# An expert layer in slots of 64 rows on four column tiles, with single output and weight buffers

## The chip, the cores and the metric

The kernel runs on one core of a Trainium2 chip. The metric is device time in microseconds, a median over repeated runs. The core has five engines that work at once and meet through semaphores: TensorE (PE; its weight loads are listed apart as PEld), VectorE (DVE), ScalarE (ACT), GpSimd (POOL) and SyncE (SP), and 16 DMA engines. All arithmetic is in float32.

## The reference

Three layers run one after the other on 4 batches of 576 tokens: a windowed attention, a mixture of 4 attention experts, and a mixture of 8 feed-forward experts. The change lies in the third, and in the few lines of the second that write its input:

```python
def _moe2_ref(x, w_gate, w_local, w1, w2):        # x: 4 x 576 x 512, 8 experts, w1: 8 x 512 x 1024
    logits = np.einsum('bsd,de->bse', x, w_gate)
    local_gate = 1.0 / (1.0 + np.exp(-np.einsum('bsd,de->bse', x, w_local).squeeze(-1)))
    for b in range(B):
        prev_e = -1
        for s in range(S):
            fresh_e = int(np.argmax(logits[b, s]))
            e = fresh_e if s == 0 or local_gate[b, s] < 0.5 else prev_e
            prev_e = e
            p = softmax(logits[b, s])             # written out in the reference
            h = np.maximum(x[b, s] @ w1[e], 0.0)
            out[b, s] = p[e] * (h @ w2[e])
```

Every token goes to exactly one expert. For the reference's inputs the eight experts get 147, 198, 389, 382, 29, 250, 455 and 454 of the 2304 tokens (worked out with the reference itself).

## The kernel before

The rows of the second layer lie in memory in the tensor `mixture_rows`, one row of 512 numbers for each token. A routing stage (`dve_route`, with small matmuls on TensorE) counts the tokens of each expert, sorts them by expert and cuts each expert's list into **slots of 128 rows**; a slot belongs to one expert, and the last slot of an expert is filled up with void rows. There is room for 25 slots (`SLOTS`); the inputs fill 2, 2, 4, 3, 1, 2, 4 and 4 slots, 22 in all, a number that the loops read from a table (`tab_i`) at run time.

One slot `s` is worked on as follows.

- GpSimd gathers its 128 rows with one indirect DMA (`gather`, L624) into one of four buffers `x_all`; ScalarE copies them to `x_slot` (`copy_x`, L1809).
- TensorE turns the rows with four transposes (`turn_x`, L1320), and VectorE moves the result out of the accumulator memory (`move_x`, L2404).
- `hidden` (L1337): 32 matmuls of a 128x128 block of w1 (the stationary operand) against the turned rows (128 columns), in two halves. ScalarE applies the relu to each half (L1818).
- `output` (L1348): 8 matmuls of a 128x128 block of the hidden values against 512 columns of w2.
- VectorE scales the result by the rows' probabilities into one of two buffers (`move_out`, L2417), and GpSimd stores it with an indirect DMA (L639).

TensorE runs `hidden(s, first half)`, `output(s-1, second half)`, `turn_x(s+1)`, `hidden(s, second half)`, `output(s, first half)`. In the profile a matmul in float32 is two instructions on TensorE, each with its own weight load.

The weights of three experts lie in SBUF at a time. Each slot's w1 is copied to a fixed place `w1_fix` (`fix_w1`: half by VectorE, L1843, half by ScalarE, L1516); w2 is read where it lies, at an address from a register. When an expert's last slot is done, SP loads w1 and w2 of the expert three further on (L460, L463; 2 MB each). Registers are filled by loads from `tab_i` and from the table `ring` (L2394, L2396, L2407, L2414 on VectorE).

Of the kernel before, what the change touches and what calls it, by code (L numbers as in the profile page):

```python
# [12 lines left out]
I32 = mybir.dt.int32  # L13
ALU = mybir.AluOpType
ACT = mybir.ActivationFunctionType
AX = mybir.AxisListType
P = 128
# [35 lines left out]
SLOTS = (B * S + EF * (P - 1)) // P  # L53
NBUF = 3
LT = B * NT
HALF = F // 2
XBUF = 4
RING = XBUF * ((SLOTS + 1) // XBUF + 1)
TPW = (B * S) // P
# [12 lines left out]
def build(nc, q, k, v, w_gate, wq, wk, wv, wo, w_gate2, w_local, w1, w2, out, xs):  # L72
    with ExitStack() as ctx:
# [97 lines left out]
        low_hot = carve(stage_b, 0, LT, P)  # L171
        token_hot = carve(stage_b, LT * P, LT, SLOTS + 1)
        prob_hot = carve(stage_b, LT * (P + SLOTS + 1), LT, SLOTS)
        reach = carve(stage_b, LT * (P + 2 * SLOTS + 1), LT, SLOTS + 1)
# [8 lines left out]
        c_row = sb("c_row", [P, P])  # L183
# [11 lines left out]
        need_c = sb("need_c", [1, SLOTS + 1, EF])  # L195

        tab_i = sb("tab_i", [1, 5, SLOTS + 1], I32)
        tok = sb("tok", [P, SLOTS + 1])
        idx_f = sb("idx_f", [P, 2, SLOTS + 1])
        idx = sb("idx", [P, 2, SLOTS + 1], I32)  # L200
        idx_out = sb("idx_out", [P, SLOTS], I32)
        p_slot = sb("p_slot", [P, SLOTS])
        fold_sel = sb("fold_sel", [P, SLOTS + 1])
        rank_i = [sb(f"rank_i{i}", [P, LT], I32) for i in range(2)]
        fold = [pt[1][:, i * P:(i + 1) * P] for i in range(2)]

        x_slot = raw_all[:, 0:D]
        w1_fix = carve(stage_b, 0, NC, F)
        hidT = raw_all[:, D:D + F]
        y_ring = [raw_all[:, (1 + i) * D + F:(2 + i) * D + F] for i in range(2)]  # L210
        y_all = raw_all[:, D + F:3 * D + F].rearrange("x (i d) -> x i d", i=2)
        x_all = heads_out[:, 0:XBUF * D].rearrange("x (i d) -> x i d", i=XBUF)

        ring = sb("ring", [1, 4, RING], I32)
        xT = pt[0]
# [57 lines left out]
        reach_ready = sem("reach_ready")  # L273
        rank_ready = sem("rank_ready")
        prob_step = sem("prob_step")
# [16 lines left out]
        xT_done = sem("xT_done")  # L292
# [3 lines left out]
        h_moved = [sem(f"h_moved{i}") for i in range(2)]  # L296
# [3 lines left out]
        out_stored = [sem(f"out_stored{i}") for i in range(2)]  # L300

        FOLD = 4
        FW = P // FOLD
        HOT = 2 * FOLD
# [93 lines left out]
        def last_slot(eng):  # L398
            return eng.value_load(tab_i[0:1, 4, 1:2], min_val=EF - 1, max_val=SLOTS - 1)
# [88 lines left out]
        def _(pool):  # L488
# [45 lines left out]
            fill(idx_f[:, :, SLOTS:], 0.0)  # L534
            fill(idx[:, 0, SLOTS:], 0)
# [9 lines left out]
            ramp(ring[0:1, 0, :], [[0, RING // XBUF], [1, XBUF]])  # L545
            ramp(ring[0:1, 1, :], [[0, RING // 2], [1, 2]])
            ramp(ring[0:1, 2, :], [[16, RING // 2], [0, 2]])
            fill(ring[0:1, 2, 0:2], 16)
            ramp(ring[0:1, 3, 1:RING - 1], [[16, RING // 2 - 1], [0, 2]])
            fill(ring[0:1, 3, 0:3], 16)  # L550
            ramp(c_row[:, :], [[1, P]])
            ramp(c_slot[:, :], [[P, SLOTS + 1]])
            ramp(c_fill[:, :], [[P, TPW]])
# [3 lines left out]
            for t in range(NT):  # L557
                ramp(tok_v[:, :, t], [[S, B]], T0[t] + 1, 1)
# [5 lines left out]
            fill(fold_sel[:, :], 0.0)  # L564
            for g in range(FOLD):
                select(fold_sel[:, :], [[-1, SLOTS + 1]], -g * FW, 1, ALU.not_equal, 1.0)
# [26 lines left out]
            for a in range(B):  # L593
# [10 lines left out]
                else:  # L604
# [8 lines left out]
            pool.wait_ge(rank_ready, 1)  # L613
            pool.wait_ge(reach_ready, 1)
            pool.tensor_tensor(token_hot, reach, c_token[:, :].unsqueeze(2).broadcast_to([P, LT, SLOTS + 1]), ALU.mult
                               ).then_inc(token_hot_ready, 1)
            pool.wait_ge(row_ready, 1)

            def gather(s):
                if s >= 2:  # L620
                    pool.wait_ge(x_gathered, 16 * (s - 1))
# [1844 lines left out]
```

## Time and profile before

| | us |
|---|---|
| median of 3 runs | 695.61 (694.68 to 696.04) |
| profiled execution, first to last instruction | 694.3 |
| TensorE busy in it | 682.3 (98%) |
| VectorE, ScalarE, GpSimd busy in it | 303.3, 285.6, 98.8 |

The profiled execution has only its span, 694.3 us; the median of the runs is 1.3 us above it, and runs differ from each other by up to 1.4 us. A matmul's row gives its whole latency, and matmuls overlap: the mean duration of one is more than the distance to the next, which the chain of waits or a row with a count shows.

### The profile page before, as it was taken

The numbers are of one execution on the slowest core, as the hardware profiler recorded it, in microseconds if no ns is written. First come the engines' busy times: TensorE is split into PE (matmuls) and PEld (weight loads), VectorE is DVE, ScalarE is ACT, GpSimd is POOL, SyncE is SP. The second block draws the span as 40 slices with busy tenths as digits, with TensorE's granted clock in tenths as the row PEclk, the third lists the DMA queues.
The fourth block names the chain that finished last, engine by engine and source line by source line (L and its number), as shares of the span: only waits on it lengthen the run. The fifth ranks groups of instructions, "written<-read, shape, count | busy, mean of one in ns | idle before, by whom it ended". The sixth has DMA issues, their size and how long they took to land.

```text
span 694.3 us, 15450 instructions
## 1 busy us (share of the span) xinstructions
PE 682.3 (98%) x5169; PEld 507.5 (73%) x5170; DVE 303.3 (44%) x915; ACT 285.6 (41%) x865; POOL 98.8 (14%) x140
## 2 busy tenths in 40 slices
PE   9999999999999999999989999999999999999997
PEld 7988867787777777775647777767777677776774
DVE  5845997178943898236476111211112111121111
ACT  4844796258853688325512222232222322223220
POOL 3410001000100001000033111221112111121113
PEclk9999999999999999999999999999999999999999
DMA  8794128232362114100153161710612760001001
GB/s 181 164 223 111 41 58 224 59 69 61 92 186 66 35 28 138 59 0 33 39 218 114 41 240 52 265 60 30 242 46 74 271 248 30 31 30 53 31 30 39
DMA packets 86787, 69.59 MB, mean 100 GB/s; under 512 B 69166, under 2 KB 69694, under 8 KB 86736
## 3 DMA queue, kind: packets, MB, share of 16 engines
q1 hardware_dynamic: 79136, 44.73, 22.9%
q0 software_dynamic: 7600, 24.19, 10.5%
q8 instruction: 31, 0.51, 0.3%
q14 instruction: 20, 0.16, 0.1%
HBM read 118.12 MB, written 11.27 MB: 186 GB/s over the span
## 4 chain that ended last, share of the span: by engine, by line
PE 97%; DVE 2%; issue 1%; DMA 1%; POOL 0%; ACT 0%; DVEq 0%; POOLq 0%
PE bank L1337 23%; PE bank L1348 22%; PE bank L826 9%; PE bank L822 5%; PE bank L747 5%; PE bank L920 5%; PE bank L905 4%; PE bank L787 4%; PE bank L876 4%; PE bank L847 3%; PE bank L760 3%; PE bank L718 2%; PE bank L725 2%; PE bank L1320 1%; PE bank L714 1%; PE bank L852 1%
## 5 line engine op out<-in xcount | busy, mean ns | idle before, releaser
L1337 PEld LDWEIGHTS bank<-pt,stage_b 128*128 128x128 f32 x1344 | 155.0, 192 | 10.0 <-issue 10.0
L1348 PE MATMUL bank<-w_all,raw_all 128*128 x352 | 158.2, 592 | 0.0
L1337 PE MATMUL bank<-pt,stage_b 128*128 128x128 f32 x1344 | 156.9, 275 | 0.0
L1818 ACT ACTIVATE raw_all<-bank 128x512 f32<-128x512 f32 x44 | 26.3, 597 | 213.6 <-PE bank L1337 213.6
L1348 PEld LDWEIGHTS bank<-w_all,raw_all 128*128 128x128 f32 x352 | 63.6, 191 | 63.6 <-issue 63.6
L2417 DVE TENSOR_SCALAR raw_all<-bank,p_slot 128x512 f32 x21 | 15.8, 751 | 208.6 <-PE bank L1348 208.6
L639 POOL DMA_INDIRECT out_dram<-raw_all,idx_out x25 | 37.6, 1505 | 246.5 <-DVE raw_all L2417 229.6
L826 PE MATMUL bank<-stage_b,w_all 128*128 128x288 f32 x256 | 68.5, 413 | 0.1
L1527 ACT ACTIVATE pr<-sm,negmax_a 96x80 f32<-96x80 f32 (+1 forms) x168 | 59.7, 359 | 0.7 <-DVE negmax_a L1870 0.6
L826 PEld LDWEIGHTS bank<-stage_b,w_all 128*128 128x128 f32 x256 | 46.4, 190 | 12.3 <-issue 1.0
L1516 ACT COPY w_sb<-bank 128x256 f32<-128x256 f32 (+5 forms) x93 | 38.0, 422 | 26.0 <-PE bank L876 24.5
L1516 ACT COPY stage_b<-w_sb 128x2048 f32 x21 | 39.9, 1898 | 19.9 <-issue 18.7
L747 PE MATMUL bank<-kT,qT 128*96 128x80 f32 (+1 forms) x336 | 41.6, 260 | 0.0
L747 PEld LDWEIGHTS bank<-kT,qT 128*96 128x96 f32 (+1 forms) x336 | 38.0, 177 | 3.8 <-issue 2.3
L822 PE MATMUL bank<-w_all,stage_b 128*128 128x260 f32 (+1 forms) x192 | 38.9, 388 | 0.0
L920 PE MATMUL bank<-w_all,OT 128*128 128x512 f32 (+1 forms) x96 | 36.0, 542 | 0.2
L1843 DVE COPY stage_b<-w_sb 128x2048 f32 x21 | 25.8, 1228 | 23.7 <-issue 21.3
L876 PE MATMUL bank<-ident,heads_out 128*128 128x128 f32 (+1 forms) x180 | 31.8, 280 | 0.7 <-ACT w_sb L1516 0.7
L1527 ACT ACTIVATION_READ_ACCUMULATOR pr<-sm,negmax_a 96x1 f32 (+1 forms) x168 | 32.1, 191 | 0.0
L822 PEld LDWEIGHTS bank<-w_all,stage_b 128*128 128x128 f32 (+1 forms) x192 | 27.6, 172 | 5.5 <-issue 0.3
L599 POOL COPY stage_b<-w_sb 128x576 f32<-128x576 f32 x8 | 5.7, 708 | 181.7 <-PE bank L826 131.8
L905 PE MATMUL bank<-w_sb,V 128*64 128x128 f32 (+2 forms) x480 | 31.5, 263 | 0.0
(231 smaller groups left out, 883.5 us busy)
## 6 DMA issues: line engine op xcount, KB each, us to landing
w_sb<-in_moe_w_dram SPq DMA_DIRECT2D x19, 2048.0 KB
w_all<-in_moe_w_dram SPq DMA_DIRECT2D x19, 2048.0 KB
w_sb<-in_moe_w_dram POOLq DMA_DIRECT2D x12, 512.0 KB, 5.0
w_all<-in_moe_w_dram POOLq DMA_DIRECT2D x12, 512.0 KB, 4.6
mixture_rows<-y_sb SPq DMA_DIRECT2D x16, 256.0 KB, 2.1
raw_all<-in_q_dram SPq DMA_DIRECT2D x28, 144.0 KB
raw_all<-in_k_dram SPq DMA_DIRECT2D x28, 144.0 KB
v_dil<-in_v_dram SPq DMA_DIRECT2D x42, 80.0 KB, 3.5
```

What stands on the lines that cost most here:

```text
L639: pool.indirect_dma_start(out=rows, out_offset=bass.IndirectOffsetOnAxis(ap=idx_out[:, s:s + 1], axis=0), in_=y_ring[s % 2], in_offset=Non ...
L747: last = pe.matmul(scores_bank(b, G)[0:M, m * nk:(m + 1) * nk], qT[s][:, blk * M:(blk + 1) * M], kT[s][:, k0:k0 + nk], start=True, stop=True)
L787: last = pe.matmul(OA[h * DH:(h + 1) * DH, m * nq:(m + 1) * nq], vt[:, h, :], pt[G % 2][0:nk, m * M + h * nq:m * M + (h + 1) * nq], start= ...
L822: last = pe.matmul(to[r:r + TILE[x], 0:VW], XT[:, c, T0[x]:T0[x] + TILE[x]], wv_sb[:, c, :], start=(c == 0), stop=(c == NC - 1))
L826: last = pe.matmul(to[:, 0:PCOLS], w[:, c, x * P:(x + 1) * P], XT[:, c, half * PCOLS:(half + 1) * PCOLS], start=(c == 0), stop=(c == NC - 1))
L876: last = pe.transpose(turned_bank(m, h)[0:TILE[kb], n * P:(n + 1) * P], rows[c % len(rows)][:, T0[kb]:T0[kb] + TILE[kb]], ident[:, :])
L905: last = pe.matmul(to[h * DH:(h + 1) * DH, 0:nq], V[0:nk, kb, e * DH:(e + 1) * DH], ptm[0:nk, w % 2, c0:c0 + nq], start=(kb == 0), stop=(k ...
L920: last = pe.matmul(X[r:r + nq, 0:n], OT[:, p, T0[t]:T0[t] + nq], wo_sb[:, p, c0:c0 + n], start=(p == 0), stop=(p == PAIR_E - 1))
L1337: last = pe.matmul(ps[half][:, f * P:(f + 1) * P], w1_sb[:, 0, c * F + at:c * F + at + P] if buf is None else w1_fix[:, c, at:at + P], xT[ ...
L1348: last = pe.matmul(ps[5], hidT[:, half * HALF + n * P:half * HALF + (n + 1) * P], w2_sb[:, bass.ds(buf, 1), half, n * D:(n + 1) * D].rearr ...
L1516: return nc.scalar.copy(o, i)
L1527: last = nc.scalar.activation(pr4[G % 4][0:M, m * nk:(m + 1) * nk], sm4[G % 4][0:M, m * nk:(m + 1) * nk], ACT.Exp, bias=negmax[G % 4][0:M, ...
```

## The change

Seven edits that belong together.

1. Slots have 64 rows (`SLOT`), and there is room for 43. The inputs fill 3, 4, 7, 6, 1, 4, 8 and 8 of them, 41 in all. A slot's rows stand as two units of 32.
2. The roles in the matmul are exchanged. In `hidden` the stationary operand is 32 rows of the slot (32 columns of the array), the moving one 256 columns of w1, and four such matmuls write to four groups of 32 partitions, that is, they use four column tiles of the array; 32 matmuls a slot. `output` has 32 matmuls of the same shape.
3. TensorE's transposes go. Rows are stored in `mixture_rows` in an order of columns (`pe_out`) in which four pieces of 128 numbers, gathered to four groups of 32 partitions, are turned by VectorE in blocks of 32x32 (`turn_x`); the hidden values too (`turn_hid`). A slot takes two gathers.
4. w2 is copied to a fixed place as well (`fix_w2`), and TensorE's loop holds no register load.
5. VectorE's order in the loop begins with the copy of w2, then the eviction (`move_out`) and the turn that the next `output` waits for.
6. There is one output buffer, `y_slot`, with another for the last slot.
7. The table `token_hot` is made by VectorE in place of GpSimd, the index of rows comes out of one matmul and one instruction, and later parts of the routing tables are made between the first slots.

```diff
+SLOT, UNIT = 64, 32
+PIECES_X = P // UNIT
+SLOTS = (B * S + EF * (SLOT - 1)) // SLOT
...
+                for u in range(2):
+                    pool.indirect_dma_start(out=x_all[:, s % XBUF, u * P:(u + 1) * P], out_offset=None, in_=pieces_of_rows,
+                                            in_offset=bass.IndirectOffsetOnAxis(ap=idx[:, s, u:u + 1], axis=0)
+                                            ).then_inc(x_first if s == 0 else x_gathered, 16)
...
             for p in range(PAIR_E):
+                by_piece = wo_sb[:, p, :].rearrange("x (b c l) -> x c b l", b=NC, c=PIECES_X)
...
+            def hidden(s, w):
+                if isinstance(s, int):
+                    pe.wait_ge(ffw_first, PIECES * 16)
+                pe.wait_ge(xT_moved, s + 1)
+                if w is w1_fix:
+                    pe.wait_ge(h_moved, s)
+                x = xT[0 if w is w1_fix else 1]
                 for c in range(NC):
+                    if w is w1_fix and c % 2 == 0:
+                        pe.wait_ge(w1_fixed[c // 2], s)
+                    by_piece = w[:, c, :].rearrange("x (b j l) -> x j b l", b=NF, j=PIECES_X)
+                    for u in range(2):
+                        for j in range(PIECES_X):
+                            last = pe.matmul(ps[u][j * UNIT:(j + 1) * UNIT, 0:F // PIECES_X].rearrange("x (b l) -> x b l", b=NF),
+                                             x[:, (u * NC + c) * UNIT:(u * NC + c + 1) * UNIT], by_piece[:, j],
+                                             start=(c == 0), stop=(c == NC - 1))
+                    if c % 2 == 1:
+                        last.then_inc(h_done[c // 2], 1)
+
+            def output(s, w):
+
+                if w is w2_fix:
                     pe.wait_ge(ff_moved, s)
+                pe.wait_ge(hidT_moved, s + 1)
+                for n in range(NF):
+                    if w is w2_fix and n % 4 == 0:
+                        pe.wait_ge(w2_fixed[n // 4], s)
+                    for u in range(2):
+                        for h in range(2):
+                            j = 2 * u + h
+                            last = pe.matmul(ps[5][j * UNIT:(j + 1) * UNIT, 0:DW],
+                                             hidT[:, (u * NF + n) * UNIT:(u * NF + n + 1) * UNIT],
+                                             w[:, n, h * DW:(h + 1) * DW], start=(n == 0), stop=(n == NF - 1))
+                    if n == 3:
+                        last.then_inc(ff_half, 1)
+                last.then_inc(ff_done, 1)
...
+        def fix_w2(copy, buf, half):
+            copy(w2_fix[:, 4 * half:4 * half + 4, :].rearrange("p c d -> p (c d)"),
+                 w2_sb[:, bass.ds(buf, 1), half, :].rearrange("p o n -> p (o n)")).then_inc(w2_fixed[half], 1)
...
+            act.wait_ge(ffw_first, PIECES * 16 * 2)
+            fix_w1(act_copy, buf, 1)
+            copy_x(2)
+            relu(0)
...
+            with act.Fori(NBUF - 1, end1) as s:
+                buf = buffer_of(act, s)
+                act.wait_ge(ff_done, s)
+                fix_w2(act_copy, buf, 1)
+                next_slot(s + 1)
...
+            tt(reach, along(r1[0][:, :], SLOTS + 1), over(c_slot[:, :], LT), ALU.is_ge)
+            v_.tensor_tensor(token_hot, reach, along(c_token[:, :], SLOTS + 1), ALU.mult).then_inc(token_hot_ready, 1)
...
+            with dve.Fori(NBUF - 2, end2) as s:
+                buf = buffer_of(dve, s + 1)
+                dve.wait_ge(ff_half, s + 1)
+                fix_w2(dve_copy, buf, 0)
+                dve.wait_ge(out_stored, 16 * s)
                 dve.wait_ge(ff_done, s + 1)
+                move_out(s, y_slot, ff_moved)
+                turn_hid(s + 1)
+                next_slot(s + 2)
```

How the rows of instructions stand. TensorE in the loop over slots, before: `bank<-pt,stage_b` are the matmuls of `hidden`, `bank<-w_all,raw_all` those of `output`, `bank<-ident,raw_all` the transposes, `TENSOR_LOAD` fills a register.

```order
L1355 TENSOR_LOAD tab_i
L1355 ISA x3
...
L1330 ISA [waits xT_moved]
L1330 TENSOR_LOAD tab_i
...
L1337 MATMUL bank<-pt,stage_b 128x128 [waits w1_fixed0,ffw_loaded]
L1337 MATMUL bank<-pt,stage_b 128x128 x15
L1348 ISA [waits h_moved1]
L1348 MATMUL bank<-w_all,raw_all 128x512
...
L1320 MATMUL bank<-ident,raw_all 128x128 [waits x_copied]
L1320 MATMUL bank<-ident,raw_all 128x128 x3
```

The same loop in the changed kernel: `bank<-raw_all,qT` is `hidden`, `bank<-stage_b,kT` is `output`.

```order
L1340 MATMUL bank<-raw_all,qT 32x256 [waits w1_fixed0,h_moved,xT_moved]
L1340 MATMUL bank<-raw_all,qT 32x256 x15
L1340 MATMUL bank<-raw_all,qT 32x256 [waits w1_fixed1]
L1349 REGISTER_ALU
L1357 MATMUL bank<-stage_b,kT 32x256 [waits w2_fixed0,hidT_moved,ff_moved]
L1357 MATMUL bank<-stage_b,kT 32x256 x15
L1357 MATMUL bank<-stage_b,kT 32x256 [waits w2_fixed1]
L1371 COMPARE_AND_BRANCH
```

The transposes and the register loads are gone from TensorE; what it waits for now includes `hidT_moved` and `w2_fixed`. VectorE in its loop, before (`stage_b<-w_sb` is `fix_w1`, `pt<-bank` is `move_x`, `raw_all<-bank,p_slot` is `move_out`):

```order
L2394 ISA [waits h_done0]
L2394 TENSOR_LOAD tab_i
...
L1843 COPY stage_b<-w_sb 128x4x512
...
L2404 COPY pt<-bank 128x512 [waits h_done1,xT_done]
...
L2414 ISA [waits out_stored0]
...
L2417 ISA [waits ff_done,out_stored1]
L2417 REGISTER_ALU
L2417 TENSOR_SCALAR raw_all<-bank,p_slot 128x512
```

And in the changed kernel (`stage_b<-w_all` is `fix_w2`, `sm<-bank,p_slot` is `move_out`, `kT<-kT` is `turn_hid`, `raw_all<-w_sb` is `fix_w1`, `qT<-qT` is `turn_x`):

```order
L1866 ISA [waits ff_half]
L1866 COPY stage_b<-w_all 128x2048
...
L2449 ISA [waits ff_done,out_stored]
L2449 TENSOR_SCALAR sm<-bank,p_slot 128x256
...
L2445 STREAM_TRANSPOSE kT<-kT 128x512 [waits h_moved]
...
L1866 ISA [waits h_done0,x_copied]
L1866 COPY raw_all<-w_sb 128x2048
L2441 STREAM_TRANSPOSE qT<-qT 128x256 [waits h_done1]
```

VectorE has five instructions on data for each slot of 64 rows where it had three for each slot of 128, and `move_out` waits for the store of the slot before.

## Rows read from the trace of the kernel before

**Rows 1.** The page's head and the busy time of each engine.
```profile
span 694.3 us, 15450 instructions
PE 682.3 (98%) x5169; PEld 507.5 (73%) x5170; DVE 303.3 (44%) x915; ACT 285.6 (41%) x865; POOL 98.8 (14%) x140
```

**Rows 2.** Groups, 360 to 694 us, TensorE: line, tiles, count | busy us, mean ns | idle.
```profile
L1348 PE MATMUL bank<-w_all,raw_all 128*128 x352 | 158.2, 592 | 0.0
L1337 PE MATMUL bank<-pt,stage_b 128*128 128x128 f32 x1344 | 156.9, 275 | 0.0
L1320 PE MATMUL bank<-ident,raw_all 128*128 128x128 f32 x88 | 13.2, 273 | 0.0
```

**Rows 3.** The chain of waits: start us, us, what held it.
```profile
371.17 3.82 PE bank L1337 x32
...
678.92 3.57 PE bank L1337 x32
682.50 6.88 PE bank L1348 x16
691.13 0.98 POOL out_dram L639
```

**Rows 4.** Timeline of SP: start us, us, issue of an expert's w1.
```profile
404.28 0.41 SPq L460 DMA_DIRECT2D w_sb<-in_moe_w_dram  x1
...
433.19 0.39 SPq L460 DMA_DIRECT2D w_sb<-in_moe_w_dram  x1
...
534.36 0.39 SPq L460 DMA_DIRECT2D w_sb<-in_moe_w_dram  x1
```

**Rows 5.** Timeline of TensorE: two stretches on column tiles: start us, us, tiles, count.
```profile
342.07 1.09 PE L905 MATMUL bank<-w_sb,V 128*64 128x128 f32 x16
...
367.13 1.29 PE L1304 MATMUL bank<-stage_b 128*25 128x128 f32 x40 [0.27 <-DVE stage_b L2302]
```

**Rows 6.** Groups by shape, 352 to 354 us, TensorE: the last tile of `pe_out`.
```profile
L920 PE MATMUL bank<-w_all,OT 128*64 128x256 f32 x8 | 1.1, 392 | 0.0
```

**Rows 7.** Groups, 360 to 694 us, of the engines beside TensorE.
```profile
L1516 ACT COPY stage_b<-w_sb 128x2048 f32 x21 | 39.9, 1898 | 19.9 <-issue 18.7 <-DMA w_sb<-in_moe_w_dram 1.0
L639 POOL DMA_INDIRECT out_dram<-raw_all,idx_out x25 | 37.6, 1505 | 246.5 <-DVE raw_all L2417 229.6 <-DVEq L2436 11.5 <-DVE raw_all L2441 4.5
...
L1818 ACT ACTIVATE raw_all<-bank 128x512 f32<-128x512 f32 x44 | 26.3, 597 | 213.6 <-PE bank L1337 213.6
L1843 DVE COPY stage_b<-w_sb 128x2048 f32 x21 | 25.8, 1228 | 23.7 <-issue 21.3 <-DMA w_sb<-in_moe_w_dram 1.2 <-DMA w_all<-in_moe_w_dram 1.2
...
L2417 DVE TENSOR_SCALAR raw_all<-bank,p_slot 128x512 f32 x21 | 15.8, 751 | 208.6 <-PE bank L1348 208.6
```

**Rows 8.** Timeline of VectorE: a copy that follows two register loads.
```profile
579.55 1.23 DVE L1843 COPY stage_b<-w_sb 128x2048 f32 x1 [1.15 <-issue]
```

**Rows 9.** The line of the output stores (L639): all 25 of them.
```profile
DMA to landing us min/median/max: 2.1/3.4/7.2
```

**Rows 10.** DMA issues, 428 to 446 us: a store beside a weight load; median us to landing.
```profile
out_dram<-raw_all,idx_out POOLq DMA_INDIRECT x1, 7.0
```

**Rows 11.** Timeline of the end of the routing and the first gathers.
```profile
358.43 0.70 DVE L2278 TENSOR_TENSOR stage_b<-r,c_slot 128x520 f32<-128x520 f32 x1
...
359.92 3.87 DVE L2288 TENSOR_TENSOR stage_b<-c_row,r 128x1024 f32<-128x1024 f32 x3 [0.15 <-DVE r L2283]
...
366.07 1.25 POOL L624 DMA_INDIRECT heads_out<-mixture_rows,idx  x1 [5.10 <-DVE idx L2298]
367.62 0.97 POOL L624 DMA_INDIRECT heads_out<-mixture_rows,idx  x1 [0.30 <-issue]
...
371.77 0.62 ACT L1809 COPY raw_all<-heads_out 128x512 f32<-128x512 f32 x1 [3.02 <-DMA heads_out<-mixture_rows,idx]
```

**Rows 12.** Stretches: length, TensorE busy (instructions), granted clock, DMA share, GB/s.
```profile
348.00:350.00 2.00, 2.00 (x4) 0.54 0.00 0
...
360.00:362.00 2.00, 0.55 (x2) 1.00 1.03 420
```

More of the change, by code:

```diff
@@ L1303, in _ @@
                 r, g = divmod(t, FOLD)
-                last = pe.matmul(ps[6][g * FW:g * FW + SLOTS, 0:P], prob_hot[:, t, :], low_hot[:, t, :],
+                last = pe.matmul(ps[6][g * FW:g * FW + SLOTS, 0:SLOT], prob_hot[:, t, :], low_hot[:, t, :],
                                  start=(r == 0), stop=(t + FOLD >= LT))
@@ L1342, in output @@
-            def output(s, half, buf, first=False):
-                pe.wait_ge(h_moved[half], s + 1)
-                if half == 0 and not first:
-                    pe.wait_ge(ff_moved, s)
-                for n in range(4):
-                    last = pe.matmul(ps[5], hidT[:, half * HALF + n * P:half * HALF + (n + 1) * P],
-                                     w2_sb[:, bass.ds(buf, 1), half, n * D:(n + 1) * D].rearrange("p o n -> p (o n)"),
-                                     start=(half == 0 and n == 0), stop=(half == 1 and n == 3))
-                if half == 1:
-                    last.then_inc(ff_done, 1)
@@ L1375, in _ @@
+            hidden(0, w1_sb[:, 0, :].rearrange("x (c f) -> x c f", c=NC))
+            hidden(1, w1_fix)
+            output(0, w2_sb[:, 0].rearrange("x a (c d) -> x (a c) d", d=D))
+            hidden(2, w1_fix)
+            output(1, w2_fix)
             pe.wait_ge(table_ready, 1)
@@ L1814, in _ @@
             act.wait_ge(buffers_ready, 1)
-            def relu(s, half):
-                act.wait_ge(h_done[half], s + 1)
-                nc.scalar.activation(hidT[:, half * HALF:(half + 1) * HALF], ps[half], ACT.Relu).then_inc(h_moved[half], 1)
-            def first_slots(s, copied=False):
-                if not copied:
-                    copy_x(s + 1)
-                for half in range(2):
-                    relu(s, half)
-                fix_w1(act, act_copy, s + 1, 1)
-            first_slots(0, True)
@@ L1827, in _ @@
-            first_slots(1)
-            act.wait_ge(table_ready, 1)
-            used = slots_used(act)
-            end = last_slot(act)
-            with act.Fori(2, end) as s:
-                first_slots(s)
-            copy_x(used)
-            for half in range(2):
-                relu(end, half)
-            act.wait_ge(xT_done, used + 1)
-            act.sem_inc(x_copied, 1)
-            with act.Fori(used, SLOTS + 1):
+            buf = buffer_of(act, 1)
+            act.wait_ge(ffw_first, PIECES * 16 * 2)
@@ L1839, in _ @@
+            act.wait_ge(ff_done, end)
+            fix_w2(act_copy, buf, 1)
+            used = slots_used(act)
+            act.wait_ge(x_copied, used)
+            with act.Fori(used, SLOTS):
                 act.sem_inc(x_copied, 1)
@@ L2420, in slot, with turn_x @@
[L2420 to L2436 removed]
+            def turn_x(s):
+                nc.vector.transpose(xT[0], x_slot).then_inc(xT_moved, 1)
```

455 lines of the change are left out of this document (240 added, 215 removed).

## The prediction

> **What bounds the kernel now.** I began with the page's busy times, to see which engine leaves no room: TensorE is busy in 98% of the span, and no other engine in more than 44% [rows 1]. Busy time alone doesn't show a bound, so the chain of waits came next. From 371.17 us, the first matmul of `hidden`, to 682.50 + 6.88 = 689.38 us, the end of the last `output`, it stays on TensorE, in steps that come back from slot to slot; only behind that does GpSimd's last store stand on it [rows 3]. The groups of that stretch give the number of slots: 88 transposes are 4 a slot, so 22 [rows 2]. A slot of 128 rows takes (689.38 - 371.17) / 22 = 14.46 us. The helpers mostly wait for TensorE: ScalarE's relu 213.6 us, VectorE's eviction 208.6 us [rows 7]. So the expert stage costs 318.2 of 694.3 us, and what counts is TensorE's time for a slot, times the number of slots, and whether the helpers keep up with it.
>
> **TensorE in the new slots.** An instruction on 128 columns follows the one before after 3.57 / 32 = 0.1116 us, one on 512 columns after 6.88 / 16 = 0.430 us [rows 3]. On the line through both, 256 columns take 0.1116 + (0.430 - 0.1116) / 3 = 0.218 us. A slot has 64 matmuls of two instructions, 128 in all. One after another they would take 27.9 us, on four tiles side by side a quarter, 32 x 0.218 = 6.97 us. Do four tiles really run side by side? The routing in the kernel before does this with `prob_hot`: 40 instructions of 128 columns on four tiles take 1.29 us, of which the last one's own latency is about 0.27, where one after another they would take 40 x 0.1116 = 4.47 us [rows 5]. If the latency counts once, 1.02 us lie between the first start and the last, which is ten rounds of four at the usual distance. On two tiles, 16 instructions take 1.09 us, again eight rounds of 0.11 and a latency [rows 5]. I therefore take the full factor of four; the upper bound is that no round overlaps the one before, at the 0.392 us that an instruction on 256 columns lasts by itself [rows 6], 12.5 us a slot.
>
> **How many slots.** The expert counts 147, 198, 389, 382, 29, 250, 455 and 454 fill 22 slots of 128 rows and 41 of 64. That the run has this routing shows in SP's weight loads: they follow each other by 28.9 us and 101.2 us, which is 2 and 7 slots of 14.46 us, as the second, and the third with the fourth, need [rows 4]. The stage becomes 41 x 6.97 = 285.8 us in place of 318.2: **-32.4 us**. Two thirds of it are void rows (2816 rows become 2624, at 14.46 / 128 us each 21.7 us), the rest is that transposes and gaps between the steps go: 128 rows now cost 13.94 us and not 14.46.
>
> **Whether VectorE and ScalarE keep up in 6.97 us.** VectorE has two copies of 1.23 us [rows 7], an eviction of half the size (0.4 to 0.5 us, from 0.751), and two turns in blocks, of 256 and 512 columns. No row shows a turn on VectorE. From below it is a copy between SBUF tiles, 0.31 us for 512 columns (a quarter of 1.23); from above I allow two passes at the eviction's speed, 1.5 us. I take 0.6 us, near the eviction's row, and 0.35 us for the small one. That gives 3.9 us, and with two register loads of some 0.6 us (two loads and an instruction that overlaps them leave a gap of 1.15 us [rows 8]) 5.1 us; with the upper bounds 6.4 us. The Trainium skill ("VectorE: DVE Perf Modes", section "The three transpose paths") gives 311 ns for 128x128 in bf16; four and two times that would be an estimated 1.2 and 0.6 us, and VectorE would be at 4.8 us plus loads; no run here shows it. ScalarE has two copies of 1.90 us, one relu of 0.60 and a copy of x of about 0.4 [rows 7], 4.8 us; three loads of 0.6 us lie partly under its copies, at worst 6.6 us. Both are under 6.97 us. Order matters as much as sums: after the end of an `output`, VectorE evicts (0.5 us) and turns the hidden values (0.6 us), and TensorE, which in the meantime runs the next `hidden` for 3.5 us, wants them at its end; 2 us are left. The other hand-overs have more. Steady state costs **0**; if helpers were late by half a microsecond in every slot, it would be +20 us.
>
> **The single output buffer.** `move_out` waits for the store of the slot before. Its loop is eviction 0.45, about 0.85 until GpSimd starts, and the landing, 3.4 us in the middle [rows 9]: 4.7 us, under 6.97. Beside a weight load a store landed after 7.0 us [rows 10], which makes 8.3 us. The 2 us left above take the first such store, a second one stalls TensorE by about 1.3 us. There are five weight loads, at 2 MB and 2 MB each about 12 us long, so 0 to 6.5 us; I take **+1.5 us**. GpSimd's own three issues, 0.97 + 0.97 + 1.5 us and 0.3 between them [rows 7, 11], are 4.3 us a slot and fit.
>
> **The routing and the start.** VectorE makes `token_hot` itself and its tables are wider: 880 elements for 520. At 1.35 ns each [rows 11] the comparison grows by 0.5 us, and `token_hot` adds 1.2. `low_hot` halves, -1.9 us of 3.87 [rows 11]; two short instructions before the index go, -0.4. So the gathers begin some 0.6 us earlier. Slot 0 needs two gathers, +1.3 us; the transposes on TensorE and their copy become one turn, -1.0 us. The start moves by **-0.3 us**, to 370.9. But the first slots are tight. The second slot's gather is now the third and fourth issue, from 368.0 us; in the kernel before the second issue, at 367.62, let ScalarE go on at 371.77, 4.15 us later [rows 11], so it lands near 373.5, in time for the second `hidden` at 374.4. The third slot's gather waits for that landing and lands about 5 us later, near 378.6, and ScalarE copies its rows ahead of the first relu. Relu and turn end near 380.1, where TensorE would have been ready at 377.9: **+2.5 us** with some smaller waits; 0 if gathers land faster, 5 at most. TensorE idles for about 2 us before its first `hidden`. The granted clock fell to 0.54 (half speed, 1.2 GHz) at 348 us, with TensorE busy throughout, but held 1.00 from 360 to 362 us with TensorE busy for 0.55 us [rows 12]; I take the nearer row, 0, and keep 3.5 us (one `hidden` at half speed) for the range.
>
> **The end.** The last `output` follows the one before without a `hidden` between, so TensorE waits for the eviction and turn, +1.3 us; the last eviction is half as long, -0.3: **+1.0 us**. The edit of `pe_out` only changes the order in which w is read, and GpSimd's constants are made at the start, where it has room (14% busy [rows 1]): 0, and 1 us at most either way.
>
> **The sum.** 694.3 - 32.4 - 0.3 + 2.5 + 1.0 + 1.5 = 666.6 us for the profiled execution. The median of the runs lies 1.3 us above that execution's span, so 667.9, rounded **668 us**, 4% less than 695.61.
>
> **Rivals.**
> 1. *Helpers late in each slot.* VectorE or ScalarE, at 5 to 6.6 us in sequence, are late by half a microsecond, each time. For it speaks that five hand-overs in a slot of half the length take the place of three; against it the 2 us of room. 41 x 0.5 = 20 us: 688 us.
> 2. *The single output buffer is the bound (slower).* If the stores land in about 7 us all the time, as beside a weight load [rows 10], because 41 x 3 small indirect transfers crowd the queues, then the loop of 8.3 us sets the slot: 41 x 8.3 = 340 us for 318.2, and with start and end 721 us. It decides from 318.2 / 41 = 7.76 us a slot, a landing of 6.45 us. Against it: the median of 3.4 us [rows 9], at half the bytes now.
> 3. *Tiles overlap in part (slower).* Over 128 instructions with 256 columns that are read in pieces of 32, four tiles might not keep the pace that 40 instructions showed. It turns slower from 7.76 / 32 = 0.242 us a round, 11% over 0.218; at the bound of 0.392 [rows 6] it is 514 us for 318.2, so 894 us. The Trainium skill ("TensorE: Matmul & The Clock Gate", section "Measured speedup vs the span model") lists 3.07 for four tiles in one case; by that a slot would be an estimated 9.1 us, and the kernel near 753 us. The trace doesn't agree: its row gives close to four once the latency is counted once [rows 5].
> 4. *The change doesn't do what it says: all 43 slots are run.* 2 x 6.97 = +14 us: 682 us. The loops end at a number from the table, as before, and 22 of 25 were run [rows 2].
>
> **How the numbers follow.** The forecast has 0.78, with its own range from 661 (no waits at the start and beside loads) to 680 (the upper ends of start, clock and loads: 2.5 + 3.5 + 5 more). Rival 1 has 0.11, rival 2 0.04, rival 3 0.05, rival 4 0.02. The range that should hold the time 8 times in 10 is 660 to 688, which takes in rivals 1 and 4 and leaves out 2 and 3 and a little on each side. What the measurement of this kernel can tell from no change is about 0.2%, 1.4 us. Faster: the forecast and rivals 1 and 4, 0.90, with some kept for causes that I don't see. Same: 0.01. Slower: 0.09.
>
> **What would show it.** In the profile after: rounds of four instructions 0.218 us apart in `hidden` and `output`, and slots 6.97 us apart on the chain; 41 of them by count; a first `hidden` near 371 us; a wait of about 2 us on the first `output`, released by VectorE's turn; waits of VectorE for stores only beside weight loads. Wrong would be: an idle time of TensorE in most slots (rivals 1 and 2, told apart by whether VectorE waits for a DMA), or longer rounds without idle time (rival 3).

## The result, and the profile after

The changed kernel takes 671.83 us (median of four runs); the kernel before took 695.43 beside it. The ratio is 0.9653, with a 95% interval from 0.9636 to 0.967: 3.5% faster, where 4% (668 us) was forecast. (One of the four runs, 742.38 us at a granted clock of 0.849, was disturbed and is left out of the ratio; the others are 670.0, 671.61 and 672.04.) The profiled execution is the one of 670.0 us.

The head of its page, beside [rows 1]:

```profile
span 668.3 us, 23282 instructions
PE 650.3 (97%) x8569; PEld 479.2 (72%) x8569; DVE 403.9 (60%) x1049; ACT 396.8 (59%) x940; POOL 221.1 (33%) x225
```

TensorE is still the bound, with more and shorter instructions; the helpers are busier, but none is near full. The groups of the expert stage on TensorE, 370 to 669 us, answer to [rows 2] (tiles, shape, count | busy us, mean ns | idle before):

```profile
L1340 PE MATMUL bank<-raw_all,qT 128*32 128x256 f32 x2560 | 147.9, 382 | 3.5 <-ACT kT L1812 3.5
L1357 PE MATMUL bank<-stage_b,kT 128*32 128x256 f32 x2560 | 146.5, 379 | 3.0 <-DVE kT L2445 1.4 <-DVE sm L2449 1.1 <-issue 0.4
```

2560 / 64 = 40 slots, and slot 0, which reads its weights in place, has rows of its own: 41, as counted. The transposes of [rows 2] are gone. Nearly all idle time of the stage is five waits, which the view of waits lists (total us, times, longest):

```profile
PE bank L1340 <- ACT kT L1812: 3.5, 1, 3.5
PE bank L1357 <- DVE kT L2445: 1.4, 1, 1.4
PE bank L1340 <- DVE qT L2452: 1.3, 1, 1.3
PE bank L1357 <- DVE sm L2449: 1.1, 1, 1.1
PE bank L1357 <- issue: 0.4, 1, 0.4
```

Each happens once, so none belongs to the steady state (the loop's repeating slots). The chain of waits, beside [rows 3], shows where they lie (start us, us, what held it; L1340 is `hidden`, L1357 `output`, L1806 `copy_x`, L1812 `relu`):

```profile
375.05 2.59 DMA qT<-mixture_rows,idx
377.66 0.29 ACT qT L1806
...
377.97 0.60 ACT kT L1812
...
378.81 5.04 PE bank L1340 x64
...
392.77 4.83 DMA out_dram<-sm,idx_out
...
398.95 3.66 PE bank L1357 x64
402.61 3.45 PE bank L1340 x64
406.07 3.45 PE bank L1357 x64
...
660.46 3.71 PE bank L1357 x64
...
665.56 0.98 POOL out_dram L646
```

From 402.61 us on `hidden` and `output` follow each other every 3.453 us: 64 instructions in 16 rounds of four, 0.2158 us a round, 6.906 us a slot. The 31 us from the first `hidden` to there are another matter. `hidden(1)`, the second slot's, starts at 378.81, after the third gather has landed, `copy_x(2)` has read it, and only then `relu(0)` has run. The timeline of TensorE shows what follows (start us, us of all its instructions):

```profile
371.66 3.66 PE L1340 MATMUL bank<-w_sb,qT 128*32 128x256 f32 x64 [1.28 <-DVE qT L2452]
378.81 5.00 PE L1340 MATMUL bank<-raw_all,qT 128*32 128x256 f32 x64 [3.49 <-ACT kT L1812]
383.63 3.64 PE L1357 MATMUL bank<-w_all,kT 128*32 128x256 f32 x64
```

`hidden(1)` takes 5.00 us where `hidden(0)`, also 64 instructions and also with the latency of its last one, takes 3.66; from its start to the next step's it is 4.82 us in place of 3.45. Its clock fell behind the wait. The granted clock by stretches (length, busy us of TensorE, weight loads, VectorE, ScalarE, GpSimd, then the clock, DMA share, GB/s):

```profile
377.00:379.00 2.00, 0.18 (x4) 0.22 (x8) 0.41 (x1) 0.90 (x2) 0.94 (x1) 0.79 0.02 6
379.00:381.00 2.00, 2.00 (x24) 0.98 (x22) 0.30 (x1) 0.00 (x0) 0.95 (x1) 0.50 0.20 66
381.00:383.00 2.00, 2.00 (x39) 1.19 (x34) 0.67 (x1) 0.00 (x0) 0.35 (x1) 0.85 0.03 8
```

0.50 is 1.2 GHz in place of 2.4. And `output(2)`, at 398.95, waits for an eviction that waits for the first store, which lands late because it is issued late.

Where the 26.0 us between the two spans (694.3 and 668.3) came from, against the terms of the prediction:

| term | predicted | measured |
|---|---|---|
| stage: 41 slots for 22 | -32.4 | 41 x 6.906 - 318.2 = -35.1 |
| start of the first `hidden` (371.17 before) | -0.3 | 371.66: +0.5 |
| waits of the first slots | +2.5 | 402.61 - 371.66 - 7 x 3.453 = +6.8 |
| store beside loads, small waits after 402.61 | +1.5 | +1.0 |
| end | +1.0 | +0.9 |
| sum | -27.7 | -25.9 |

Of the 6.8 us of the first slots, 3.5 are the wait at `hidden(1)`, 1.4 the clock behind it (4.82 - 3.45) and 1.1 the wait for the first store; 0.8 are small hand-overs. The sum is right within 2 us because two mis-sized terms, of opposite sign, cancel in part. The experiments are on the larger one, and on the three rivals that spoke of the steady state.

### The profile page after: what moved, and what is told of

Same layout as the page of the kernel before. It is cut to its first block, busy times and chain, and to the rows that moved or that the text cites. A ratio compares the mean times of both kernels' runs of the same rounds, so it can differ in the third digit from the quotient of the medians.

```text
span 668.3 us, 23282 instructions
## 1 busy us (share of the span) xinstructions
PE 650.3 (97%) x8569; PEld 479.2 (72%) x8569; DVE 403.9 (60%) x1049; ACT 396.8 (59%) x940; POOL 221.1 (33%) x225
## 4 chain that ended last, share of the span: by engine, by line
PE 93%; DVE 3%; DMA 1%; issue 1%; POOL 1%; ACT 0%; DVEq 0%; POOLq 0%
PE bank L1357 20%; PE bank L1340 20%; PE bank L832 10%; PE bank L828 5%; PE bank L753 5%; PE bank L927 5%; PE bank L911 4%; PE bank L793 4%; PE bank L882 4%; PE bank L853 3%; PE bank L766 3%; PE bank L724 2%; PE bank L731 2%; PE bank L720 1%; PE bank L858 1%; PE bank L946 1%
## 5 line engine op out<-in xcount | busy, mean ns | idle before, releaser
L1340 PE MATMUL bank<-raw_all,qT 128*32 128x256 f32 x2560 | 147.9, 382 | 3.5 <-ACT kT L1812 3.5
L1357 PE MATMUL bank<-stage_b,kT 128*32 128x256 f32 x2560 | 146.5, 379 | 3.0 <-DVE kT L2445 1.4
L633 POOL DMA_INDIRECT qT<-mixture_rows,idx x86 | 131.1, 1525 | 48.0 <-issue 21.3
L1340 PEld LDWEIGHTS bank<-raw_all,qT 128*32 128x32 f32 x2560 | 100.0, 111 | 43.5 <-issue 5.2
L1357 PEld LDWEIGHTS bank<-stage_b,kT 128*32 128x32 f32 x2560 | 99.4, 110 | 42.5 <-DVE sm L2449 2.4
L1510 ACT COPY stage_b<-w_all 128x2048 f32 x40 | 76.0, 1901 | 36.1 <-PE bank L1357 36.1
L1510 ACT COPY raw_all<-w_sb 128x2048 f32 x40 | 76.1, 1903 | 11.1 <-PE bank L1340 5.5
L646 POOL DMA_INDIRECT out_dram<-sm,idx_out x43 | 54.6, 1269 | 73.6 <-DVE sm L2449 40.2
L1866 DVE COPY stage_b<-w_all 128x2048 f32 x40 | 49.1, 1228 | 48.7 <-PE bank L1357 48.6
L1866 DVE COPY raw_all<-w_sb 128x2048 f32 x40 | 49.3, 1234 | 36.3 <-ACT qT L1806 32.4
L1510 ACT COPY w_sb<-bank 128x256 f32<-128x256 f32 (+5 forms) x93 | 38.0, 422 | 26.0 <-PE bank L882 24.5
L1812 ACT ACTIVATE kT<-bank 128x512 f32<-128x512 f32 x41 | 24.5, 598 | 47.8 <-PE bank L1340 44.3
L2449 DVE TENSOR_SCALAR sm<-bank,p_slot 128x256 f32<-128x256 f32 x41 | 19.8, 484 | 39.9 <-DMA out_dram<-sm,idx_out 20.1
```

Of the source, the lines that this page charges most:

```text
L633: pool.indirect_dma_start(out=x_all[:, s % XBUF, u * P:(u + 1) * P], out_offset=None, in_=pieces_of_rows, in_offset=bass.IndirectOffsetOnA ...
L646: pool.indirect_dma_start(out=halves, out_offset=bass.IndirectOffsetOnAxis(ap=idx_out[:, s:s + 1], axis=0), in_=y_slot if s + 1 < SLOTS el ...
L1340: last = pe.matmul(ps[u][j * UNIT:(j + 1) * UNIT, 0:F // PIECES_X].rearrange("x (b l) -> x b l", b=NF), x[:, (u * NC + c) * UNIT:(u * NC + ...
L1357: last = pe.matmul(ps[5][j * UNIT:(j + 1) * UNIT, 0:DW], hidT[:, (u * NF + n) * UNIT:(u * NF + n + 1) * UNIT], w[:, n, h * DW:(h + 1) * DW ...
L1510: return nc.scalar.copy(o, i)
L1866: return nc.vector.tensor_copy(o, i)
```

## The experiments

The second runs of the changed kernel itself are the base.

> The changed kernel as it is, as the base for the runs beside it: 671.8 us as in its first runs (670.0 to 672.0). The kernel before 695.4. Nothing is tested by it.

669.26 us, from 666.67 to 672.81 in six runs, ratio to before 0.9628 [0.96, 0.9657]. The spread has a form: three executions at a granted clock of 1.000 (spans 664.9 to 665.8) and three at 0.993 or 0.994 (669.0 to 671.1). The profiled one is of the first kind. It has the same wait at `hidden(1)`, 3.36 us, but the clock holds behind it, and `hidden(1)` takes 3.66 us:

```profile
377.00:379.00 2.00, 1.53 (x29) 1.15 (x33) 0.71 (x1) 0.21 (x1) 1.44 (x2) 1.00 0.12 33
379.00:381.00 2.00, 2.00 (x44) 1.47 (x40) 1.23 (x1) 0.00 (x0) 0.00 (x0) 1.00 0.16 41
```

So the same idle time lets the clock fall in some executions and not in others. The two profiles differ by 2.5 us in span: 1.2 us stand ahead of the first `hidden` (370.45 for 371.66; only the first profile has a low clock at 348 us), and 1.4 in `hidden(1)`.

**One edit: the relu first** (e1)

```diff
-            copy_x(2)
             relu(0)
+            copy_x(2)
```

> One edit to the changed kernel: at the start of the slots ScalarE does relu(0) first and copy_x(2) after it. Theory: the 3.49 us that hidden(1) waits is relu(0) standing behind copy_x(2), which waits for the third gather (landed at 377.66); with relu(0) first hidden(1) starts right behind hidden(0), so TensorE has no such gap and its granted clock does not fall to 0.50 behind it (another 1.59 us). 3.5 to 5.1 us fewer: 666.7 to 668.3 us against 671.8. Rival A: the gather sets the pace anyway (x of slot 2 is needed by hidden(2)), the wait only moves to hidden(2) or to the first output: 0 to 1 us fewer. Rival B: the clock falls all the same, since it fell for the small work of the routing before the first slot and not for the gap: 3.5 us fewer and the 5.04 us phase stays.

668.32 us beside 669.26: 0.9 us less, with overlapping intervals (0.9592 [0.957, 0.9614]). The theory named the queue rightly and its length wrongly. The wait at `hidden(1)` goes from 3.4 to 1.64 us, and no execution is at a clock of 0.995 or less, but it does not vanish. ScalarE in the changed kernel, and in this one (start us, us, line, operation; L1510 is the copy of w1), shows why:

```profile
373.56 0.41 ACT L1806 COPY qT<-qT 128x256 f32<-128x256 f32 x1 [4.59 <-DMA qT<-mixture_rows,idx]
374.45 1.90 ACT L1510 COPY raw_all<-w_sb 128x2048 f32 x1 [0.48 <-issue]
377.66 0.40 ACT L1806 COPY qT<-qT 128x256 f32<-128x256 f32 x1 [1.31 <-DMA qT<-mixture_rows,idx]
377.97 0.59 ACT L1812 ACTIVATE kT<-bank 128x512 f32<-128x512 f32 x1
```

```profile
373.17 0.41 ACT L1806 COPY qT<-qT 128x256 f32<-128x256 f32 x1 [4.60 <-DMA qT<-mixture_rows,idx]
374.05 1.90 ACT L1510 COPY raw_all<-w_sb 128x2048 f32 x1 [0.48 <-issue]
375.85 0.59 ACT L1812 ACTIVATE kT<-bank 128x512 f32<-128x512 f32 x1
```

Behind `copy_x(2)` stands a second obstacle: the copy of w1, 1.90 us, itself behind `copy_x(1)` and the second gather. `relu(0)` moves up by 2.1 us (1.9 counted from `hidden(0)`), not by 3.5. What it gained is partly given back: TensorE in this execution waits three times for an eviction that waits for a store, once at the first store and twice beside the weight load issued at 534.24 us:

```profile
395.77 3.66 PE L1357 MATMUL bank<-stage_b,kT 128*32 128x256 f32 x64 [1.10 <-DVE sm L2449]
542.43 3.66 PE L1357 MATMUL bank<-stage_b,kT 128*32 128x256 f32 x64 [1.32 <-DVE sm L2449]
550.62 3.66 PE L1357 MATMUL bank<-stage_b,kT 128*32 128x256 f32 x64 [1.08 <-DVE sm L2449]
```

The prediction's term for the single buffer (0 to 6.5, taken as 1.5) is of this kind and this place: it gave one stall of about 1.3 us to the second store beside a load. Here one load brings two, of 1.32 and 1.08 us, and the other loads none.

**Two output buffers** (e3)

```diff
-        y_slot, y_last = sm[0][:, 0:DW], sm[0][:, DW:2 * DW]
+        y_all = carve(sm[0], 0, 2, DW)
+        y_last = sm[1][:, 0:DW]
...
-                dve.wait_ge(out_stored, 16 * s)
+                    dve.wait_ge(out_stored[0], 16 * (s // 2))
+                    dve.wait_ge(out_stored[1], 16 * (r // 2))
```

(r is s - 1; the store of slot s raises out_stored[s % 2].)

> One edit to the changed kernel: two output buffers in place of one, each with its own semaphore of stored rows; VectorE waits for the store of two slots back (for the last two slots as before). Theory: VectorE's 20.1 us of waits for the landing of a store (11 slots) goes, but hardly any of it stood before TensorE: only the 1.08 us at output(2) and 0.42 us beside a weight load; 1.0 to 1.5 us fewer, 670.3 to 670.8 against 671.8. Rival: the waits of VectorE are paid for by TensorE in parts that the chain does not name: up to 20 us fewer, clearly below 668. Other side: the two waits and the register arithmetic on every slot cost VectorE more than they free: 671.8 or more.

666.58 us beside 669.26, 0.9582 [0.9568, 0.9597]: 2.7 us less, more than the theory's 1.5 and far from the rival's 20. VectorE's waits before the eviction (390 to 668 us; with the edit `move_out` is L2453 and `output` L1359):

```profile
DVE sm L2453 <- PE bank L1359: 24.6, 33, 3.9
DVE sm L2453 <- DMA out_dram<-sm,idx_out: 3.9, 6, 0.7
```

The waits for a store go from 20.1 to 3.9 us (in the changed kernel 11 waits, 3.0 at the longest), and TensorE no longer waits for an eviction at all; the 20 us had indeed stood beside its work, but for 1.5 to 3.5 us in the executions profiled (1.1 + 0.4 in the changed kernel's, 3.5 in e1's). The theory had read its size from the one profile, at the low end of that.

**Two neighbours on one column tile** (e2), **and four** (e8)

In the changed order two instructions (the two of one matmul) go to a tile, then two to the next. Here four do, and then eight:

```diff
-                    for u in range(2):
-                        for j in range(PIECES_X):
+                    for j in range(PIECES_X):
+                        for u in range(2):
```

> One edit to the changed kernel: in hidden the two units of a column tile stand side by side (loops c, tile, unit in place of c, unit, tile), so that two neighbouring instructions write the same column tile and the next tile's come behind them. The same 64 instructions and bytes. Theory: instructions start in their order, and one that needs a tile still in use holds all behind it back; so two of the same tile take one after the other, and only the tiles of neighbouring pairs overlap: of each eight instructions four starts are held by 0.216 us, 0.86 us for eight in place of 0.43, hidden 6.9 in place of 3.45 us, 41 slots x 3.45 = 141 us more, about 813 us. Rival: the queue starts whatever tile is free, or the stream has a fixed 0.054 us for each instruction whatever its tile: hidden stays at 3.45 us and the time at 671.8.

670.78 us (0.9636 [0.962, 0.9653]): the same as the changed kernel. The theory falls: with four in a row to one tile, `hidden` keeps its distance of 3.45 us. So the order was taken further:

```diff
-                for c in range(NC):
...
+                for half in range(2):
+                    for j in range(PIECES_X):
+                        for u, c in ((u, c) for u in range(2) for c in range(2 * half, 2 * half + 2)):
```

> As the kernel with neighbours on one column tile in hidden, but further: eight instructions in a row go to the same column tile (half of the depth, both units), then eight to the next. Four in a row had cost nothing (hidden 3.45 us). Theory A: an instruction is queued ahead for its tile only over a few places; with eight in a row the other tiles run dry, and hidden takes up to 0.216 x 64 = 13.8 us if nothing overlaps, 7 to 12 us if tiles overlap where the groups meet: 41 x 3.5 to 8.5 us, 815 to 1020 us. Theory B: the order of tiles doesn't matter to the stream: hidden stays at 3.45 us, 667 to 672 us.

816.26 us, 1.1738 [1.1719, 1.1757], the lower end of theory A. `hidden` alone pays (groups of TensorE, 400 to 760 us):

```profile
L1340 PE MATMUL bank<-raw_all,qT 128*32 128x256 f32 x2175 | 276.8, 382 | 0.0
L1356 PE MATMUL bank<-stage_b,kT 128*32 128x256 f32 x2173 | 152.1, 380 | 0.0
```

The counts are equal, no wait is listed, and the mean of one instruction is the same 0.38 us; but `hidden` occupies 276.8 us, `output` 152.1. 145 us more in 41 slots is 3.5 us each, so `hidden` goes at half its pace. This is the third rival, and what decides it here is not how many instructions there are but in what order they stand in the stream. In the changed kernel the tile changes after every two; changing it after every eight would have made the change slower than no change. (In this order neighbouring matmuls also add to the same place in the accumulator memory. The kernel before does that in its `hidden` too, at its full 0.1116 us, so it hardly explains the loss; on column tiles the two were not tried apart.)

**More work on VectorE** (e5)

```diff
+                nc.vector.tensor_copy(heads_out[:, 256:2048].rearrange("x (c f) -> x c f", c=2),
+                                      w1_sb[:, bass.ds(buf, 1), :].rearrange("p o (c f) -> p (o c) f", c=NC)[:, 0:2, 0:896])
                 fix_w1(dve_copy, buf, 0)
```

> The changed kernel with one more copy on VectorE in each slot from the third on (128x1792 out of the same half of w1 into memory that nothing reads, some 1.07 us by the 1.23 us of 128x2048), ahead of its copy of w1: VectorE's work in a slot goes from some 4.1 us to 5.2 of 6.9, plus its register loads. Theory: VectorE has that much room and TensorE never waits for it: 0 to +2 us. Rival (the first of the prediction, helpers late): the order of its work leaves no room; each slot is late by 0.3 to 1.1 us, +12 to +43 us.

668.6 us (0.9615 [0.9598, 0.9631]), no slower than the changed kernel, with 1.10 us more on VectorE per slot:

```profile
L2477 DVE COPY heads_out<-w_sb 128x1792 f32 x36 | 39.7, 1103 | 31.6 <-ACT qT L1806 30.3 <-PE bank L1340 1.2
```

The first rival would have needed VectorE half a microsecond late per slot; in the loop it is more than 1 us from being late at this place of its order. Once, at `hidden(3)`, the first step of the loop, TensorE did wait 1.0 us for VectorE's turn behind the added copy.

**The kernel before without the transposes** (b1; from the fourth slot on the rows of the third are used again)

```diff
             def turn_x(s, first=False):
+                if not isinstance(s, int):
+                    pe.wait_ge(x_copied, s + 1)
+                    pe.sem_inc(xT_done, 1)
+                    return
```

> The kernel before with the four transposes of x left out of the slots from the fourth on (19 of 22; x of the third slot is used again, so the outputs are of other rows). It measures one part of the prediction's term for the stage: of 32.4 us fewer, 21.7 were put to the void rows and 10.7 to the transposes and the gaps around them. Theory: four transposes stand on TensorE's path for 0.39 us a slot and the gaps around them go too: 7.4 to 9.5 us fewer, 686.4 to 688.5 against 695.9. Rival: without them TensorE waits as long for the copy of x or the eviction behind it: 0 to 2 us fewer.

686.71 us (0.988 [0.9864, 0.9896]), 8.7 us less for 19 slots, 0.46 us each; for 22 slots 10.1. The prediction gave 10.7 to this part. On the chain a late slot is now two pieces with nothing between:

```profile
670.04 3.57 PE bank L1341 x32
673.61 6.88 PE bank L1352 x16
```

The void rows, the other part, were not tried by themselves. This profile shows one more thing: its clock held 1.00 at 348 us and fell behind the partly idle 360 to 362 us, the very stretch of [rows 12] in which the kernel before had kept it (columns as above):

```profile
360.00:362.00 2.00, 1.08 (x20) 0.91 (x20) 2.00 (x3) 0.00 (x0) 0.00 (x0) 1.00 1.05 406
362.00:364.00 2.00, 2.00 (x28) 1.47 (x28) 1.38 (x4) 0.27 (x1) 0.00 (x0) 0.58 1.00 399
364.00:366.00 2.00, 2.00 (x7) 1.19 (x6) 1.28 (x5) 0.00 (x0) 0.48 (x1) 0.57 0.74 274
```

**Work in the wait: seven matmuls** (f1), **then three** (f2)

```diff
             hidden(0, w1_sb[:, 0, :].rearrange("x (c f) -> x c f", c=NC))
+            turn_wide(7)
             hidden(1, w1_fix)
```

> One edit to the changed kernel: seven matmuls of 128x512 whose result is not read, between hidden(0) and hidden(1) on TensorE, where it waits 3.4 us for relu(0) (7 x 0.43 = 3.0 us). The changed kernel's own executions fall into two kinds: granted clock 1.000 (666.7 to 667.6 us; hidden(1) takes 3.69 us behind the wait) and 0.993 to 0.994 (670.9 to 672.8 us; hidden(1) takes 5.0 us at a granted clock of 0.50 to 0.60). Theory: the clock falls because TensorE stood idle in that wait; with work in it the clock stays at 1.00 in all executions, 666.7 to 668 us each, median some 2 us under the changed kernel's. Rival A: what differs is earlier (the clock at 348 us was 0.50 in the one kind and 1.00 in the other), and the fall at hidden(1) comes all the same: still two kinds, 667 and 671 us. Other side: the seven go past relu(0) and hold hidden(1) up, up to 1 us more.

670.92 us (0.9663 [0.9646, 0.968]). The other side came true, by a wrong count: a matmul is two instructions here, so the seven last 6.21 us, and `hidden(1)` starts, counted from `hidden(0)`, 2.8 us later than in a0's profile:

```profile
373.39 6.21 PE bank L1267 x14
379.59 3.59 PE bank L1340 x64
```

The clock did not fall at `hidden(1)` in the profiled execution, but it had not fallen at 348 us either, so this one doesn't test the rival. With `turn_wide(3)`:

> As the kernel with seven matmuls of 128x512 between hidden(0) and hidden(1), but three: the seven took 14 instructions of 0.44 us, 6.21 us, and held hidden(1) up to 379.59 us; three take 2.7 us of the 3.4 us wait. Without them 11 of 24 undisturbed executions of kernels with this wait have a granted clock of 0.991 to 0.995 over the run; with the wait filled or cut to 1.6 us or less, none of 15. Theory: the idle wait is what lets the clock fall there. No execution at 0.995 or below; spans of 665 to 667.5 us (664.9 to 665.8 at a clock of 1.000, up to 2 us more at 0.996 to 0.997, where it fell earlier), none of 668.3 to 671 as without them. Rival: the fall needs no idle wait (it goes with the one at 348 us), and the seven only hid it behind their own length: some of the five at 0.991 to 0.995, spans of 668 to 671.

668.8 us (0.9616 [0.9599, 0.9632]): none of the five is at 0.995 or less; spans from 665.4 to 668.8, a little over the range expected, with 3.5 us of waits for stores in the profiled one. That execution speaks against the rival: the clock had fallen at 348 us and yet holds behind the filled wait.

```profile
348.00:350.00 2.00, 2.00 (x4) 0.77 (x3) 1.69 (x8) 0.00 (x0) 0.00 (x0) 0.50 0.00 0
...
379.00:381.00 2.00, 2.00 (x44) 1.45 (x39) 0.38 (x1) 0.00 (x0) 0.72 (x1) 1.00 0.25 74
```

In the profiles of the changed kernel, e2, e3 and e5, where the wait is 3.4 to 3.5 us, it had fallen there too and fell again at `hidden(1)`; in a0's it did neither.

The executions of these kernels by the mean granted clock of the run (spans in us; idle time from the one profile of each):

| kernel | idle before `hidden(1)` | clock 0.991 to 0.995 | 0.996 to 0.998 | 0.999 to 1.000 |
|---|---|---|---|---|
| changed, and a0 | 3.4 to 3.5 | 6: 668.3 to 671.1 | none | 3: 664.9 to 665.8 |
| e2 | 3.4 | 1: 670.4 | 3: 667.5 to 669.2 | none |
| e3 | 3.4 | 2: 665.7, 665.9 | 2: 664.3, 664.8 | 1: 664.0 |
| e5 | 3.5 | 2: 671.4, 671.8 | 3: 666.6 to 667.0 | 1: 665.3 |
| e1 | 1.6 | none | 1: 667.3 | 4: 663.0 to 667.1 |
| f2 | 0.8 | none | 1: 668.8 | 4: 665.4 to 667.9 |
| f1 | none | none | 3: 669.2 to 670.7 | 2: 667.5, 668.4 |

With the long wait 11 of 24 executions are at 0.995 or less, without it (e7 below too) none of 20; of those at 0.998 or less it is 11 of 19 against none of 7. That the eleven fell a second time at `hidden(1)` is seen in the four that were profiled and inferred for the others: a mean does not say where the clock fell, and b1's 0.996 comes from another place than the 0.997 of f2.

**The start in another order, and two buffers** (e7)

```diff
-            copy_x(1)
             act.wait_ge(buffers_ready, 1)
             buf = buffer_of(act, 1)
             act.wait_ge(ffw_first, PIECES * 16 * 2)
             fix_w1(act_copy, buf, 1)
-            copy_x(2)
+            copy_x(1)
             relu(0)
+            copy_x(2)
...
             turn_x(1)
+            dve_route_rows(dve)
             buf = buffer_of(dve, 2)
             turn_hid(0)
```

(with the two buffers of e3; `dve_route_rows` leaves its place behind `turn_hid(1)`.)

> The changed kernel with two output buffers, and with the start in another order: ScalarE copies its half of w1 before copy_x(1) and does relu(0) before copy_x(2); VectorE makes the row numbers of the stores (dve_route_rows) between turn_x(1) and turn_hid(0) in place of after move_out(0). With relu(0) first alone, relu(0) still stood behind that w1 copy and the second gather, and hidden(1) started at 376.70 in place of 377.47 us. Theory: hidden(1) then starts at 375.2 to 375.5, some 2 us earlier than in the changed kernel, the first store goes out before output(2) needs the buffer, and the two buffers take the waits behind it: 3.5 us below the changed kernel at full clock (667.2), so 663 to 665 us. Rival: the table of loads (dve_route_counts, which SP and ScalarE wait for ahead of hidden(3)) sets the time of hidden(3) (393.7 us with two buffers alone) whatever comes before: no more than two buffers alone, 665.5 to 667.5.

663.29 us (0.9553 [0.9539, 0.9566]), at clocks of 0.997 to 1.000, 1% below the changed kernel and 4.5% below the one before. TensorE's waits from 366 us to the end:

```profile
PE bank L1359 <- DVE kT L2447: 1.5, 1, 1.5
PE bank L1342 <- DVE qT L2456: 1.3, 1, 1.3
PE bank L1342 <- ACT kT L1814: 0.9, 1, 0.9
```

Three are left: the last `output`, the first `hidden`, and 0.9 us of the 3.4 at `hidden(1)`. The rival (the table of loads sets `hidden(3)`) falls: that work moved forward with the rest, and `hidden(3)` starts at 388.34 us in place of 393.67.

## Why the prediction was right, and where it was not

- **The stage** carried the result, and its mechanism was right: four tiles side by side, 41 slots, no helper in the way. The Trainium skill ("TensorE: Matmul & The Clock Gate", section "Measured speedup vs the span model") lists 3.07 for four tiles, but for four that split the array by rows, on 512 columns; the estimate of 753 us that the prediction made from it took them for column tiles. Here, on column tiles, it is 27.9 / 6.906 = 4.0, with the prediction's estimate of 27.9 us for one after another, as the 40 instructions of [rows 5] had shown. The round was 0.2158 us and not 0.218: a straight line between 128 and 512 columns was 1% off, which in 1312 rounds is 2.6 us. e8 shows that the rival of tiles that overlap in part was real; the prediction was saved by the order of the loops, which it did not weigh: on this point it was lucky.
- **Helpers late**: right that they are not; e5 shows 1 us of room in the loop. The turns took 0.70 and 0.44 us for the estimated 0.6 and 0.35. The estimate from the Trainium skill ("VectorE: DVE Perf Modes", section "The three transpose paths"), 1.2 and 0.6, was too high for these blocks. VectorE's five steps sum to 4.09 us a slot (predicted 3.9).
- **The first slots** are the step that failed: "Relu and turn end near 380.1, where TensorE would have been ready at 377.9: +2.5 us". Relu and gather were late as foreseen (378.57 and 377.66), but the one that waits is not the first `output`: `hidden(1)` writes the banks that `relu(0)` reads, and has to wait for the relu itself, one whole `hidden` earlier in TensorE's order. That costs 3.5 us. e1 and e7 change the order ahead of the relu, and the wait shrinks to 1.6 and 0.9 us; e7, which also makes the row numbers of the stores earlier, takes 2.0 us (by the ratios) to 3.3 us (by the medians) less than e3 with the same two buffers.
- **The clock**: taken as 0, with 3.5 us kept for the range. It fell in the profiled execution, for 1.4 us (2.9 us in e5's, where `hidden(1)` took 6.52 and not 3.66). The row that the prediction leaned on, idle time from 360 to 362 us at a clock of 1.00 [rows 12], showed that a wait need not lower the clock, not that it can't; b1's profile has the fall behind that very stretch.
- **The first store** was not in the sum: 1.1 us at `output(2)`, since the row numbers of the stores were made behind `move_out(0)` and the store went out at 392.77 us. e3 and e7 take it away.
- **The single buffer** beside loads (+1.5) and **the end** (+1.0) came out at 1.0 and 0.9, the first by the luck of the execution: its one wait beside a load was 0.4 us, where e1's profile has 1.32 and 1.08.
- **The range**: the lower end of the forecast's own range, 661 us, is not reached by the terms that it names (667.9 - 2.5 - 1.5 = 663.9); nothing hung on it. The distance from 668 to 671.83 us is smaller than what the kernel's own executions differ by: 666.67 to 672.81 us in a0.

Open is why the clock falls ahead of the first slot in some executions, at 346 to 352 us in most of the profiles that show it: the kernel before does it too (spans of 692.4 to 693.2 us at a clock of 0.998 or more, 693.7 to 694.9 at 0.996 or 0.997), and no experiment touched that place.

## What to carry to other kernels

When a pipeline's stages become half as long, price its first two turns apart from its steady state, and follow each semaphore to the instruction that waits for it first: that may be the next writer of a buffer and not the reader of the result. Read an in-order helper's queue all the way back; taking away the first thing in front of a late step gains only the distance to the second. For column tiles, alternate them closely in the stream (here two and four in a row to one tile were as good, eight were not), and check the pace by rounds and not by the mean of one instruction, which looks the same at half the pace.

## What the runs showed of the hardware

- Instructions for four column tiles keep the full pace when two or four in a row go to the same tile, and half of it when eight do (3.45, 3.45 and about 7 us for 64).
- After 3.4 to 3.5 us without work TensorE ran at 0.50 of its clock (1.2 GHz) in the profiled execution of the changed kernel and at 1.00 in a0's, the same program; with 2.8 us of work put into that wait (f2) it held 1.00 in the one profiled, and none of five had a mean of 0.995 or less.
- The turn in blocks on VectorE takes 0.70 us for 128x512 and 0.44 us for 128x256 in f32.
- GpSimd's issue of a gather took 0.94 to 0.97 us at the start (the first 1.60) and 1525 ns on average over all 86 (131.1 us), and of a store 1269 ns on average; what makes it longer later was not tried.
